# Two-phase pairs for four of layer 1's nine token chunks instead of two, with attention in the remaining five and layer 2's weight sums made inside the pairs

**Trace summary.** One profiled execution on the slowest core, in us unless ns is written; L12 is line 12 of the kernel. 1 busy time (PEld: TensorE's weight loads), 2 busy tenths in 40 slices (PEclk: granted clock), 3 DMA queues, 4 the chain that ended last, 5 costly groups with the idle time before them and its releaser, 6 DMA issues.

```text
span 1650.9 us, 23782 instructions
## 1 busy us (share of the span) xinstructions
PE 1643.2 (100%) x9238; PEld 1387.4 (84%) x9238; DVE 985.9 (60%) x1287; ACT 846.1 (51%) x1332; POOL 361.6 (22%) x383
## 2 busy tenths in 40 slices
PE   9999999999999999999999999999999999999998
PEld 7878877887888788878888888889989988998898
DVE  6665455555555553345444387679667956895684
ACT  5544444444444443344546744774576557556743
POOL 5333466556655652210000000000000000000000
PEclk9999999999999999999999999999999999999999
DMA  7563778778777662257805575566557565756563
GB/s 178 145 171 108 224 216 254 225 224 255 233 241 232 204 217 73 75 161 242 280 4 201 207 271 188 199 239 234 206 185 268 192 217 188 272 186 216 199 218 126
DMA packets 214096, 329.06 MB, mean 199 GB/s; under 512 B 46816, under 2 KB 159456, under 8 KB 199904
## 3 DMA queue, kind: packets, MB, share of 16 engines
q1 hardware_dynamic: 213984, 327.54, 60.3%
HBM read 233.83 MB, written 93.65 MB: 198 GB/s over the span
## 4 chain that ended last, share of the span: by engine, by line
PE 99%; DVE 0%; ACT 0%; issue 0%; POOL 0%; ACTq 0%; DVEq 0%; POOLq 0%
PE ps_y L1578 22%; PE ps_h L1536 21%; PE ps_y L1628 12%; PE ps_y L1670 8%; PE ps_a L1670 8%; PE ps_a L1628 7%; PE ps_h L1628 5%; PE ps_h L1670 3%; PE ps_a L1486 2%; PE ps_a L1510 2%; PE ps_a L1676 2%; PE ps_y L1676 2%; PE ps_a L1523 2%; PE ps_a L1500 1%; PE ps_h L1676 1%; PE ps_y L1418 0%
## 5 line engine op out<-in xcount | busy, mean ns | idle before, releaser
L1536 PE MATMUL ps_h<-xc,w_hi 128*128 128x512 f32 x1008 | 319.9, 398 | 0.0
L1578 PE MATMUL ps_y<-g_hl,w_hi 128*128 128x512 f32 x896 | 285.4, 400 | 0.4 <-DVE g_hl L1179 0.4
L1173 DVE TENSOR_TENSOR sq_f<-act_f 128x512 f32<-128x512 f32 x112 | 87.1, 778 | 275.7 <-ACT act_f L904 275.7
L1536 PEld LDWEIGHTS ps_h<-xc,w_hi 128*128 128x128 f32 x1008 | 183.1, 188 | 46.3 <-issue 12.3
L1578 PEld LDWEIGHTS ps_y<-g_hl,w_hi 128*128 128x128 f32 x896 | 162.1, 188 | 42.3 <-issue 13.1
L1536 PE MATMUL ps_h<-xc,w_lo 128*128 128x512 f32 x504 | 197.3, 391 | 0.0
L904 ACT ACTIVATE act_f<-ps_h 128x512 f32<-128x512 f32 x112 | 66.9, 597 | 228.1 <-PE ps_h L1536 227.3
L1628 PE MATMUL ps_y<-w_hi,xc 128*128 128x512 f32 x560 | 182.2, 389 | 0.0
L1578 PE MATMUL ps_y<-g_hl,w_lo 128*128 128x512 f32 x448 | 175.4, 392 | 0.0
L753 POOL TENSOR_TENSOR kv_raw<-kv_raw 72x512 f32<-72x512 f32 x112 | 140.1, 1251 | 4.4
L1670 PE MATMUL ps_a<-xc,ring 128*128 128x256 f32 x1152 | 137.8, 280 | 0.0
(11 more groups left out here) (165 smaller groups left out, 2786.2 us busy)
## 6 DMA issues: line engine op xcount, KB each, us to landing
xc<-w_out_ops SPq DMA_DIRECT2D x70, 1024.0 KB, 5.0
xc<-w_in_ops SPq DMA_DIRECT2D x40, 1536.0 KB, 6.5
attn_out_hl<-xo_hl SPq DMA_DIRECT2D x44, 288.0 KB, 2.4
xc<-attn_out_hl SPq DMA_DIRECT2D x24, 512.0 KB, 4.6
xc<-w_in_ops SPq DMA_DIRECT2D x40, 256.0 KB, 6.9
stage<-in_moe_w_in SPq DMA_DIRECT2D x32, 256.0 KB, 3.6
stage<-in_moe_w_out SPq DMA_DIRECT2D x32, 256.0 KB, 4.6
stage<-in_moe_w_in SPq DMA_DIRECT2D x64, 128.0 KB, 2.8
```

The lines of the kernel that those rows point to most:

```text
L1173: nc.vector.tensor_tensor(sq_f[:, f % 2, :], act_f[:, f % 2, :], act_f[:, f % 2, :], ALU.mult).then_inc(square_done, 1)
L1536: mm = nc.tensor.matmul(ps_h[:, f % 2, :], left[:, f, kd * P:(kd + 1) * P], xc[:, buf, right, kd, :], start=(kd == 0 and n == 0), stop=(kd ...
L1578: mm = nc.tensor.matmul(ps_y[:, m, :], left, right, start=(f == 0 and n == 0), stop=(f == NF - 1 and n == 2))
```

**Timings so far.**

| what | value |
|---|---|
| time, median of 3 runs | 1653.32 us (1652.52 to 1653.33) |
| profiled execution, time | 1652.95 us |
| profiled execution, span | 1650.9 us |
| PE busy | 1643.2 us (100%) |
| DVE busy | 985.9 us (60%) |
| ACT busy | 846.1 us (51%) |
| POOL busy | 361.6 us (22%) |
| chain that ended last | PE 99% |
| mean granted TensorE clock | 0.999 of full speed |
| DMA | 329.06 MB, mean 199 GB/s |

**Task.**

```python
# q, k, v: (8, 8, 576, 64); x after attention: 4608 tokens x 512
def _attn_ref(q, k, v):
    k_p = k.reshape(B, H, Sp, pool, D).mean(axis=3)     # pool = 8, Sp = 72
    v_p = v.reshape(B, H, Sp, pool, D).mean(axis=3)
    scores = scale * np.matmul(q, k_p.transpose(0, 1, 3, 2))
    scores = scores - np.max(scores, axis=-1, keepdims=True)
    attn = np.exp(scores)
    attn = attn / (np.sum(attn, axis=-1, keepdims=True) + 1e-09)
    return np.matmul(attn, v_p)

def _moe_ref(x, w_in, w_out):      # layer 1: 512 -> 2048 -> 512
    h = np.maximum(x @ w_in, 0.0)
    return h * h @ w_out

def _moe2_ref(x, w_in, w_out):     # layer 2: 512 -> 2048 -> 512
    h = x @ w_in
    g = np.where(h >= 1, h, np.where(h <= -1, 0.0, (h + 1) ** 2 / 4))
    return g @ w_out
```

**Patch.** NPAIR1 goes from 1 to 2. Layer 1's chunks 0 to 4 stay plain and chunks 5 to 8 become two pairs; the 171 attention slots are spread over five chunks instead of seven. During plain chunks 1 to 3 only layer 1's sixteen weight sums are made, and its blocks are stored every three steps instead of every four. Layer 2's sixteen sums are made one per step of phase one of layer 1's two pairs (the first pair makes those of w_in2, the second those of w_out2): SyncE loads 512 KB of raw weights into a row of `stage`, GpSimd makes four sums, ScalarE rounds the high part, VectorE subtracts the low part, and SyncE stores both parts (512 KB each). A row of `stage` is loaded again only when its earlier stores have landed. `past_ring` is 64 KB of room that is only declared; the new semaphores' declarations are left out below.

```diff
@@ -72,7 +72,7 @@
     QT = 96
     NJ = HALF // QT
     NU = KD * 2
-    NPAIR1 = 1
+    NPAIR1 = 2
     NS = NC - 2 * NPAIR1
     SPLIT_END = NS * CHUNK
     NUT = (B - 1) * NU
@@ -163,10 +163,11 @@
         k_sum = sb("k_sum", [SP_, 2, D])
         v_sum = sb("v_sum", [SP_, 2, 2, D])
 
-        sum_hi = sb("sum_hi", [P, 4 * 2 * P], F32R)
         k_bd = sb("k_bd", [P, 2 * SP_])
         ident = sb("ident", [P, P])
         warm = sb("warm", [P, P], F32R)
+        past_ring = sb("past_ring", [P, P])
+        sum_hi = sb("sum_hi", [P, 4 * 2 * P], F32R)
 
 
         ps_h = ctx.enter_context(nc.psum_tensor("ps_h", [P, 2, BANK], F32))
@@ -220,10 +221,25 @@
             return y_room[:, 1, m, :]
 
         sum_raw = [stage[:, 2 * i:2 * i + 2, DM:] for i in range(2)]
-        SUMS = [(out_side, layer, n) for layer in range(2) for out_side in range(2) for n in range(NP)]
+        SUMS = [(out_side, 0, n) for out_side in range(2) for n in range(NP)]
+        SUMS2 = [(out_side, 1, n) for out_side in range(2) for n in range(NP)]
         SUM_STEP = [(c, f) for c in range(1, NS - 1) for f in range(2 if c == 1 else 0, NF)]
         SUM_LOADS = [1 if out_side else 4 for out_side, layer, n in SUMS]
         assert 2 * len(SUMS) + 4 <= len(SUM_STEP)
+
+        def sum2_rows(h):
+            return stage[:, h % NP % 3, :]
+
+        def sum2_high(h):
+            return stage[:, 3, :].bitcast(F32R) if h % 2 else sum_hi[:]
+
+        def sum2_stores(h):
+
+            return 2 * DMA * sum(g % NP % 3 == h % NP % 3 for g in range(h + 1))
+
+        def sum2_loads(h):
+
+            return DMA * sum(1 if SUMS2[g][0] else 4 for g in range(h + 1) if g % NP % 3 == h % NP % 3)
 
         def sum_at(c, f, late):
...
@@ -554,6 +575,33 @@
                     sp.dma_start(into[1, :, 3 + 2 * a:5 + 2 * a, :],
                                  sum_raw[h % 2][:, a, :].rearrange("p (o c) -> p o c", o=2)).then_inc(done, DMA)
 
+            def load_sum2(h):
+                out_side, layer, n = SUMS2[h]
+                at = h % NP % 3
+                if h % NP < 3:
+                    sp.wait_ge(y_stored[at], DMA * (NS + 1 + h // NP))
+                else:
+                    sp.wait_ge(sum2_stored[at], sum2_stores(h - 3))
+                if out_side:
+                    rows = w_out2.rearrange("(n i p) d -> n p i d", i=2, p=P)[n]
+                    sp.dma_start(sum2_rows(h).rearrange("p (i d) -> p i d", i=2), rows).then_inc(sum2_loaded[at], DMA)
+                else:
+                    cols = w_in2.rearrange("(x j p) (n i c) -> n x i p j c", x=2, p=P, i=2, c=P)[n]
+                    for q, (x, i) in enumerate([(0, 0), (0, 1), (1, 1), (1, 0)]):
+                        sp.dma_start(sum2_rows(h)[:, q * 2 * P:(q + 1) * 2 * P].rearrange("p (j c) -> p j c", j=2),
+                                     cols[x, i]).then_inc(sum2_loaded[at], DMA)
+
+            def store_sum2(h):
+                out_side, layer, n = SUMS2[h]
+                sp.wait_ge(sum2_ready, h + 1)
+                if out_side:
+                    into = wo[1].rearrange("o p s (l c) -> s l p o c", l=2)[n]
+                else:
+                    into = wq[1].rearrange("n p (o l c) -> n l p o c", l=2, c=2 * P)[n]
+                for l, half in enumerate((sum2_high(h).bitcast(F32), sum2_rows(h))):
+                    sp.dma_start(into[l, :, 3:, :], half.rearrange("p (o c) -> p o c", o=4)
+                                 ).then_inc(sum2_stored[h % NP % 3], DMA)
+
             def store_in_blocks(layer, n, done):
                 for l, half in enumerate((w_hi, w_lo)):
                     into = wq[layer][n].rearrange("p (o l c) -> l p o c", l=2, c=2 * P)[l]
@@ -572,8 +620,10 @@
                 n = LOADS * p + s
                 half, turn = load_place(n)
                 if p == NPAIR1 and s == 0:
-                    for n in range(NP):
-                        sp.wait_ge(in2_stored[n], 4 * DMA)
+                    for done in in2_stored:
+                        sp.wait_ge(done, 4 * DMA)
+                    for h in range(len(SUMS2) - 3, len(SUMS2)):
+                        sp.wait_ge(sum2_stored[h % NP % 3], sum2_stores(h))
                 if s >= 2:
                     sp.wait_ge(product_done, done1(p, s - 2, 5))
                 elif p:
@@ -620,15 +670,29 @@
                                  stage[:, i, :].rearrange("p (g t) -> p g t", g=2)).then_inc(y_stored[i], DMA)
 
             def pair(p, more):
+                sums = LAYER[p] == 0
+                if sums:
+                    load_sum2(NP * p)
+                    load_sum2(NP * p + 1)
                 for s in range(2, NP):
                     load_ops1(p, s)
+                    if sums:
+                        if s >= 3:
+                            store_sum2(NP * p + s - 3)
+                        load_sum2(NP * p + s)
                 load_ops2(p, 0)
+                if sums:
+                    store_sum2(NP * p + NP - 3)
                 load_ops2(p, 1)
+                if sums:
+                    store_sum2(NP * p + NP - 2)
                 if more:
                     load_raw(False, p + 1)
                 for k in range(NPROD):
                     if k + 2 < NPROD:
                         load_ops2(p, k + 2)
+                        if sums and k == 0:
+                            store_sum2(NP * p + NP - 1)
                     elif more:
                         load_ops1(p + 1, k + 2 - NPROD)
                     if k == 2:
@@ -684,8 +748,8 @@
                     h = sum_at(c, f, 0)
                     if h is not None:
                         load_sum(h)
-                    if 1 <= c < NS - 1 and f % 4 == 1 and 4 * (c - 1) + f // 4 < 2 * NP:
-                        n = 4 * (c - 1) + f // 4
+                    n, rest = divmod(NF * (c - 1) + f, 3)
+                    if 1 <= c < NS - 1 and rest == 1 and n < 2 * NP:
                         if n == 0:
                             sp.wait_ge(w_first, 6)
                             sp.wait_ge(w_ready, NF - 3)
@@ -784,6 +848,21 @@
                     if i:
                         pool.wait_ge(sum_done, 4 * h + i)
                     nc.gpsimd.tensor_tensor(into, left, right, op).then_inc(sum_done, 1)
+
+            def make_sum2(h):
+                out_side, layer, n = SUMS2[h]
+                b = [sum2_rows(h)[:, i * 2 * P:(i + 1) * 2 * P] for i in range(4)]
+                if out_side:
+                    steps = [(b[0], b[1], b[0], ALU.subtract), (b[1], b[3], b[1], ALU.subtract),
+                             (b[3], b[3], b[0], ALU.subtract), (b[2], b[3], b[2], ALU.subtract)]
+                else:
+                    steps = [(b[2], b[1], b[2], ALU.add), (b[1], b[0], b[1], ALU.subtract),
+                             (b[0], b[2], b[0], ALU.subtract), (b[3], b[3], b[0], ALU.subtract)]
+                pool.wait_ge(sum2_loaded[h % NP % 3], sum2_loads(h))
+                for i, (into, left, right, op) in enumerate(steps):
+                    if i:
+                        pool.wait_ge(sum2_done, 4 * h + i)
+                    nc.gpsimd.tensor_tensor(into, left, right, op).then_inc(sum2_done, 1)
 
             for i in range(3):
                 first_add_v(0, i)
@@ -813,6 +892,8 @@
                         h = sum_at(c, f, 2)
                         if h is not None and side == 0:
                             make_sum(h)
+            for h in range(len(SUMS2)):
+                make_sum2(h)
 
 
         @block.scalar
@@ -931,6 +1012,16 @@
                     act.wait_ge(sum_stored[(h - 1) % 2], 3 * DMA * ((h + 1) // 2))
                 nc.scalar.copy(sum_hi[:].rearrange("p (a c) -> p a c", a=2), sum_raw[h % 2]).then_inc(sum_hi_done, 1)
 
+            def sum2_round(h):
+                act.wait_ge(sum2_done, 4 * (h + 1))
+                if h == 0:
+                    act.wait_ge(sum_stored[(len(SUMS) - 1) % 2], 3 * DMA * ((len(SUMS) + 1) // 2))
+                if h % NP == 1:
+                    act.wait_ge(y_stored[3], DMA * (NS + 1 + h // NP))
+                if h >= 2:
+                    act.wait_ge(sum2_stored[(h - 2) % NP % 3], sum2_stores(h - 2))
+                nc.scalar.copy(sum2_high(h), sum2_rows(h)).then_inc(sum2_hi_done, 1)
+
             def op_high(first, p, o):
                 act.wait_ge(raw_loaded, 4 * DMA * (p + 1))
                 if o in (T1, T2, T3, T4):
@@ -985,6 +1076,8 @@
                 if g:
                     act.wait_ge(h22_ready, g)
                 nc.scalar.copy(u3_t[:], bank[0]).then_inc(u3_copied, 1)
+                if LAYER[p] == 0 and s < NP - 1:
+                    sum2_round(NP * p + s)
 
             def ring_high(p, k, sp):
                 at = used2(p, k, sp) - 1
@@ -1001,6 +1094,9 @@
             def block_copy(p, k, into, i, signal):
                 act.wait_ge(ring_used, used2(p, k, 3))
                 act.wait_ge(y_stored[i], DMA * (NS + 1 + p))
+                if LAYER[p] == 0:
```

(18 more changed lines are left out.)

**Effect.** The kernel now needs 4.0% more time.

The changed kernel took 1718.04 us (median of 4 runs, 1716.56 to 1723.39) against 1653.24 us before: a ratio of 1.0399, 95% interval 1.0375 to 1.0422, or 64.8 us more.

What follows compares the result with a forecast made beforehand. TensorE was taken to bound the kernel everywhere the change acts. Passes removed -21.7, phase one's DMA +7 and attention's waits +1 gave -14 us, so 1639 us, range 1630 to 1652.

Steps and rivals of the forecast that it cites:

- the passes that go: Two plain chunks (768 passes) replaced by a layer 1 pair (672): 96 passes fewer at 0.226 us, 21.7 us saved.
- the step grows to 10.5 to 12 us: Phase one: operands 6.4 us, store 3.0 to 3.7, raw load 1 to 2, against a step of 9.5 us.
- what DMA gives back: Phase one: added loads and stores of 0.5 and 1.05 MB a step may cost back part of the saving.
- About 3 us of slack: Phase one: after this slack, longer steps cost 3 to 5 us in each pair's six streamed steps; 7 us for both.
- The attention's part grows by 7/5: Five plain chunks: POOL from 59% to about 70%, DMA 0.76 to about 0.82; fits, with perhaps 1 us of waits.
- The strongest way to end slower: Phase one: SyncE waits for stores in program order, steps of 12.5 us or more, up to 1672 us; slower 0.09.

**Why the prediction was wrong.**

The prediction was 1639 us, 14 us faster; the kernel became 64.8 us slower. **The main cause is the way in which layer 2's weight sums were put into phase one of layer 1's pairs: with all of their loads, sums, splits and stores left out, the changed kernel took 1664.5 us instead of 1718.0, so they cost 53.5 us. (Layer 2's pairs then read layer 1's stored blocks, the same bytes.) Of these, 49.9 us came back with all the traffic and all the arithmetic kept, by moving instructions within the queues of SyncE, ScalarE and VectorE alone (1668.2 us).** The second cause is the attention packed into five chunks: that packing alone, put into the kernel before, added 30.0 us (1653.2 to 1683.2 us).

The points of the prediction, in turn:

- **TensorE bounds the kernel, and the passes that go are worth 21.7 us.** Right in kind, slightly too large. It priced all 672 passes of a pair at phase one's pace. In the changed kernel's chain 12 passes of a plain chunk or of phase one take 2.72 us, but 48 passes of phase two take 11.20 us, 0.233 us each. So the 768 passes of two plain chunks, less 336 of each kind, are worth 432 x 2.72 / 12 - 336 x 11.20 / 48 = 19.5 us. By the runs it is 18.7 us: the kernel before with the attention packed into five chunks took 1683.2 us, the changed kernel without layer 2's sums 1664.5 us.
- **A raw load waits for the stores issued just before it, and the step grows to 10.5 to 12 us.** This was the right mechanism with the wrong size: a turn of SyncE's loop took 13.0 to 13.5 us in the first pair, and TensorE's steps 12.8 us on average there and 12.3 us in the second pair. The prediction added the landing times of a transfer of operands (6.4 us), of a store (3.0 to 3.7 us) and of the raw load, the store's from a stretch where no transfer beside it was larger than 512 KB. In the changed kernel the stores that SyncE waited for took 9.6 to 10.8 us to land, issued right behind 1792 KB of operands; with the instructions of SyncE, ScalarE and VectorE moved, the same stores took 3.6 and 4.7 us in the median. And SyncE itself spent 3.4 us of a turn in the first pair on issuing seven DMAs at 0.37 to 0.47 us each, which the sum did not have at all.
- **Only what DMA gives back was counted in phase one.** Here a whole term was missing: the in-order queues of the engines. ScalarE's 1.05 us rounding and VectorE's 1.2 to 1.5 us subtraction of a sum stood right ahead of the hidden block that TensorE waits for at the start of the next step. With SyncE's loop gone and this left in, a step still took 10.7 us against 9.5 and the kernel 1699.4 us; with only this moved and the loop left in, 1692.2 us. In the first step of each pair, where no sum is ready yet, it made TensorE wait for a raw load, four sums on GpSimd, the rounding and the subtraction: 7.66 and 7.59 us.
- **About 3 us of slack, 3 to 5 us lost in each pair, 7 us for both.** This is the term that failed most. It is too small even by the prediction's own figures: 1 to 2.5 us more in each of six steps, less 3 us, is 3 to 12 us a pair. The slack was assumed for the operands, which are loaded two steps ahead. In the changed kernel no wait of TensorE's matmuls in phase one is for operands: in each of 14 steps it waited for VectorE, which stood behind ScalarE, and ScalarE had waited for a store in eight of them and for GpSimd in two. That path had no slack. 53.5 us was lost where 7 us was forecast.
- **The attention's part grows by 7/5, engines at 70%, so about 1 us.** This step was wrong by 29 us. The busy shares did not even rise: GpSimd was at 59% and DMA at 0.71, where 70% and 0.82 were expected. The waits came from the placement: at 0.88 half steps a slot, 18 half steps hold two slots back to back (1 before), and TensorE waited 17 times, 0.6 to 2.1 us each, for work of the other engines that one group of passes would have hidden. At 1.0, with a single such half step as before, the kernel took 1653.5 us, the same as before.
- **The strongest way to end slower: each step of phase one at 12.5 us, up to 1672 us.** It named SyncE's waits, and the length of a step was about right. It lacked the 15.3 us of waits in the two first steps and the 30.0 us of the attention, and ending slower at all was given a chance of 0.09.

With the saving worked out from the passes and the two costs measured, the sum closes: -19.5 + 30.0 + 53.5 = 64.0 us, against 64.8 us measured.

Bandwidth was the natural suspect, at 3328 KB a step in 9.5 us, or 358 GB/s. With the instructions of SyncE, ScalarE and VectorE moved and all the traffic kept (1668.2 us), the DMA engines carried 339 GB/s at a 98% busy share over 55 us, and only 3.7 us were lost in all against no sums at all. The Trainium skill, page "DMA: Bandwidth & Descriptors", section "Specifications", puts the HBM limit of one core at about 358 GB/s. The mean measured here lies just below it, while single slices of 1.4 us in the same 55 us show up to 411 GB/s. The same page of the Trainium skill, in "Anatomy of one DMA — SWDGE (gpsimd) path", says that DMA engines do not wait on semaphores, and that the issuing sequencer does the waiting before it dispatches. This case's trace agrees for DMAs issued by SyncE: its queue stood waiting for landed stores for 90.9 us from 720 to 1045 us in the changed kernel, ahead of operand loads that needed none of it, and for 7.0 us with the raw load ahead of the store and each store a step earlier.

Of those 3.7 us little can be bandwidth: TensorE waited 0.2 us for operands and, once, 0.8 us behind a late raw load; the other waits in phase one, 2.9 us, are for ScalarE's copy that stands behind the rounding. TensorE's waits are 39.3 of the 53.5 us and 25.5 of the 30.0 us. How much of the rest is the lower clock after a wait was not separated.

**What to carry to other kernels.**

Before work is put into a stretch where another engine is busy all the time, walk through each in-order queue and ask what stands right behind the new instruction and who waits for that; the issuing queue counts, with its time for each DMA and every wait for a landed store. Look at the first round by itself, where nothing has been prepared ahead. Price a loop by its full turn (issue, transfers queued ahead, landing), not by landing times from stretches where less was queued. When interleaved work is packed closer, count the places where two dependent pieces meet with no filler between them; the cost steps up there, and busy shares do not show it.

**What the runs showed of the hardware that was not expected.**

TensorE paid for a wait a second time through its clock. In the changed kernel's first step with a sum it was idle for 7.66 us, up to 743.43 us. The granted clock was 0.96 in the first whole window of that wait (737 to 740 us), 0.50, that is 1.2 GHz, in the next and in the one in which the passes began, and 1.00 (2.4 GHz) from 749 us on:

```profile
740.00:743.00 3.00, 0.00 (x0) 0.00 (x0) 1.77 (x2) 2.68 (x4) 2.84 (x4) 0.50 0.95 386
743.00:746.00 3.00, 2.57 (x6) 2.13 (x7) 0.29 (x1) 1.26 (x2) 1.01 (x2) 0.50 0.77 240
746.00:749.00 3.00, 3.00 (x13) 2.41 (x13) 1.38 (x2) 1.26 (x2) 2.37 (x4) 0.90 0.00 0
749.00:752.00 3.00, 3.00 (x15) 2.49 (x14) 0.00 (x0) 1.75 (x3) 0.58 (x1) 1.00 0.02 5
```

```profile
743.43 0.77 PE L1735 MATMUL ps_h<-w_hi,xc 128*128 128x512 f32 x1 [7.66 <-DVE g_late L1342]
744.00 0.63 PE L1735 MATMUL ps_h<-w_lo,xc 128*128 128x512 f32 x1
744.42 1.06 PE L1735 MATMUL ps_h<-w_hi,xc 128*128 128x512 f32 x2
```

The second and third rows start 0.42 us apart, where passes at full clock follow each other at 0.227 us; the first six took 2.90 us instead of 1.36. The changed kernel's mean clock was 0.987, against 0.999 before and 0.997 with layer 2's sums left out, or with all of them kept and the instructions of the three engines moved. How many microseconds of its time this is was not measured.
